# Layer two of a two-layer mixture of experts: the step's two groups of transposes put together inside the second product

## What was changed

In steps 46 to 78 (`inside`), TensorE no longer transposes the next x behind the first product nor the relu values behind the second product. Both groups, x first, now stand between the two halves of the second product of the tile before. ScalarE's copy of the second half of the transposed relu values gets a wait until that second product has ended, since it overwrites the hh half which that product still reads.

```diff
+        def inside(n):
+            return TILES + SOON <= n < TILES + SURE
...
             def round_hidden(n):
                 for half, src in enumerate((b_ta, b_tb)):
                     eng.wait_ge(s_th, 2 * n + half + 1)
+                    if half and inside(n):
+                        eng.wait_ge(s_tile, n + 1)
...
-            def second_product(p_, n):
+            def second_product(p_, n, between=None):
                 for half in range(2):
+                    if half and between:
+                        between()
...
-            def second_of(n):
+            def second_of(n, between=None):
...
-                second_product(place_in[n], n)
+                second_product(place_in[n], n, between)
...
                     first_of(n, {TILES: lambda: rank2(GROUPS - 2), TILES + 2: last_rank}.get(n))
-                    x_transposed(n + 1)
+                    if not inside(n):
+                        x_transposed(n + 1)
...
-                if prev and sure(n - 1):
+                if prev and inside(n):
+                    second_of(n - 1, lambda: (x_transposed(n + 1), hidden_transposed(n)))
+                elif prev and sure(n - 1):
                     second_of(n - 1)
...
-                if now and sure(n):
+                if inside(n):
+                    pass
+                elif now and sure(n):
                     hidden_transposed(n)
```

## What the kernel has to compute

```python
out = np.zeros((N, D), dtype=np.float32)          # N 4608, D 512, E 8, F 1024
for e in range(E):
    mask = e_idx == e
    if not mask.any():
        continue
    h = np.maximum(x[mask] @ w1[e], 0.0)
    ye = h @ w2[e]
    out[mask] = gate_w[mask, None] * eom[mask, e, None] * ye
return out.astype(np.float32)
```

## Where the time went without the edit

| | |
|---|---|
| median of 3 runs | 1434.16 us (1433.61 to 1434.31) |
| profiled execution, its own time | 1437.18 us |
| its span | 1435.4 us |
| PE busy | 1395.2 us (97%) |
| DVE, ACT, POOL busy | 698.4, 534.0, 484.2 us |
| mean granted clock of TensorE | 0.989 |

### Profiler output for the unedited kernel

The page is one execution under the profiler, slowest core; times in us unless marked ns, Lnnn a source line. Parts: engine busy times, 40 slices in busy tenths (PEclk is TensorE's granted clock), DMA queues, the critical chain, the costliest instruction groups (busy, mean ns, idle before and its releaser), DMA issues. The chain is left out here.

```text
span 1435.4 us, 37371 instructions
## 1 busy us (share of the span) xinstructions
PE 1395.2 (97%) x12102; PEld 1181.8 (82%) x12102; DVE 698.4 (49%) x1347; ACT 534.0 (37%) x940; POOL 484.2 (34%) x595
## 2 busy tenths in 40 slices
PE   6999999999999999999999999789999999999997
PEld 6999999998778888888888888668888888888886
DVE  3677677676954233253523235556223455344352
ACT  4666666666333222142422224213112233223231
POOL 2325443444533223233423325333222222222221
PEclk9999999999999999999999999899999999999999
DMA  6545555467253111142411113344112343342211
GB/s 148 124 110 111 99 115 116 106 143 227 70 207 126 38 44 40 43 120 66 156 38 45 39 38 111 75 153 156 47 46 77 121 163 106 99 155 98 97 44 36
DMA packets 150256, 141.82 MB, mean 99 GB/s; under 512 B 97739, under 2 KB 117483, under 8 KB 149552
## 3 DMA queue, kind: packets, MB, share of 16 engines
q1 hardware_dynamic: 121712, 83.87, 20.6%
q0 software_dynamic: 24576, 54.98, 14.2%
q10 hardware_dynamic: 3776, 0.33, 0.2%
HBM read 105.92 MB, written 32.67 MB: 97 GB/s over the span
## 5 line engine op out<-in xcount | busy, mean ns | idle before, releaser
L1765 PE MATMUL bank<-wts,hh 128*128 (+1 forms) x1280 | 328.5, 399 | 0.9 <-ACT hh L890 0.9
L1765 PEld LDWEIGHTS bank<-wts,hh 128*128 128x128 f32 x1280 | 236.3, 190 | 55.0 <-issue 8.8
L1748 PE MATMUL bank<-wts,xh 128*128 (+1 forms) x640 | 259.6, 406 | 9.5 <-issue 7.5
L1750 PE MATMUL bank<-wts,xl 128*128 (+1 forms) x640 | 252.0, 394 | 0.0
L1749 PE MATMUL bank<-wts,xh 128*128 (+1 forms) x640 | 251.1, 392 | 0.0
L890 ACT ACTIVATE hh<-bank 128x512 fp32r<-128x512 f32 x160 | 87.0, 595 | 430.1 <-PE bank L1795 430.0
L1386 DVE TENSOR_SCALAR ys<-bank,pair 128x512 f32<-128x512 f32 x80 | 60.0, 751 | 290.5 <-PE bank L1765 290.4
L1765 PE MATMUL bank<-wts,hl 128*128 (+1 forms) x640 | 172.6, 392 | 0.0
L1376 DVE TENSOR_SCALAR hid<-bank 128x512 f32<-128x512 f32 x80 | 55.2, 690 | 203.1 <-PE bank L1750 202.5
L661 POOL DMA_INDIRECT x_tokens<-ys,pair x43 | 43.7, 1016 | 315.5 <-DVE ys L1386 303.1
L661 POOL DMA_INDIRECT out<-ys,pair x40 | 40.8, 1019 | 323.2 <-DVE ys L1386 303.9
(11 more groups left out here) (276 smaller groups left out, 2075.1 us busy)
## 6 DMA issues: line engine op xcount, KB each, us to landing
raw<-in_moe_w SPq DMA_DIRECT2D x52, 1024.0 KB, 7.2
ks<-in_k SPq DMA_DIRECT2D x64, 128.0 KB, 3.0
qs<-in_q SPq DMA_DIRECT2D x64, 128.0 KB, 3.6
x_tokens<-xo SPq DMA_DIRECT2D x32, 256.0 KB, 5.2
vs<-in_v POOLq DMA_DIRECT2D x58, 128.0 KB, 4.1
wts<-raw POOLq DMA_DIRECT2D x4, 1024.0 KB, 6.8
xin<-x_tokens,pair POOLq DMA_INDIRECT x86, 4.3
bins<-pair,idx POOLq DMA_INDIRECT x83, 3.7
```

What stands on the lines that cost most here:

```text
L1748: eng.matmul(dst[:, :], xh[:, c, :], wh, start=c == 0, stop=False)
L1750: last = eng.matmul(dst[:, :], xl[:, c, :], wh, start=False, stop=c == DC - 1)
L1765: last = eng.matmul(b_y[:, :], h_[:, c, :], wts[:, bass.ds(p_, 1), s_, at:at + D], start=c + m + s_ == 0, stop=c + m == FC)
```

## Timing with the edit

About level: a run takes 0.28% more time than it did.

The changed kernel takes 1438.24 us, the kernel before in the same runs 1433.82 us: a ratio of 1.0028 (95% interval 1.002 to 1.0037), so 4 us slower (2.9 to 5.3 us). The prediction of 1431.8 us (1429.8 to 1434.2) had the wrong sign.

A forecast was written before the change was run, and what follows sets the result against it. TensorE's own instruction stream was taken as the bound, at 12.29 us a step; 0.06 to 0.10 us less in each of 33 steps, 2 to 3 us in all, gave 1431.8 us, between 1429.8 and 1434.2.

The forecast's parts named there:

- One seam less: Layer two: twelve transposes in one group, 0.06 to 0.10 us less in each of 33 steps, 2 to 3 us in all.
- the group of twelve: Transposes of relu values and x in one group: 1.27 us instead of 1.35 us for eight and four apart.
- A slack of 0.8 us at the transposes: Splitting steps: relu ends 8.2 us after the first product began, its transposes come at some 9.0 us, so no stall.
- A miss was priced at its own length, 0.5 us: Splitting steps, about a dozen: missing the margin of 0.8 us would cost about 0.5 us each.
- The strongest way to the other side: Weight pieces shift a little over a microsecond later, about a dozen splitting steps miss the margin: 1438 us; chance slower 0.07.
- The next x has room, and ScalarE's new wait costs nothing: Next x has about 3.5 us for ScalarE copy and VectorE subtraction, 0.7 us each; ScalarE's wait falls in idle time.

## Afterwards

### Why the prediction was wrong

The main cause of the 4 us: in seven steps, those in which the first half of an expert's weights is split, VectorE hands over its half of the relu values late. TensorE's sequencer, the part that issues its instructions, stands at the wait for them: its next entry starts 0.06 us after the relu's end each time. The array, which executes, is hardly held: in two of the seven steps the relu ends 0.06 us before the transposes of its half start, in the other five 0.26 to 0.44 us before. But the sequencer then no longer runs far enough ahead. It issues the twelve matmuls left, reads two registers for the next tile, and TensorE stands idle for 0.17 to 0.97 us ahead of the next first product. Those seven steps take 3.65 us more than seven of the kernel before (12.29 us each), the six behind them 0.47 us more, and the gain of the other 22, about 0.05 us a step, is 1.2 us. That is the 2.9 us by which these 35 steps of the trace, 47 to 81, are longer (433.18 us against 430.27); the runs give 4 us (2.9 to 5.3), and where the rest lies is open.

The cause was shown from both ends. With the registers read ahead of the wait and the relu as late as ever, the kernel took 1433.32 us against 1435.19 us before (ratio 0.9986, where the changed kernel had 1.0028). With the relu taken ahead of VectorE's second weight piece and the registers left alone, it took 1433.68 us (0.9991). With the relu values' transposes moved alone, it took 1440.07 us (1.0034).

- **One seam less, a change between matmuls and transposes, was to save 2 to 3 us: half right.** The steps without a gap take 12.21 or 12.25 us, in the kernel with the early relu all of them 12.25, against 12.29. That is 0.04 to 0.08 us a step, and with the early relu 430.27 - 428.87 = 1.4 us over the 35 steps. The term that was off is the group of twelve: I put it at 1.27 us with its seam, and it takes 1.23 us and a first group of hh matmuls 0.12 us longer than its like, 1.35 us. The first product behind matmuls takes 5.44 us (1097.82 to 1103.26) and behind transposes took 5.57 us (1113.38 to 1118.95); of these 0.13 us the group of twelve gives 0.08 back (1.23 us against 0.79 + 0.36).
- **A slack of 0.8 us at the transposes, hence no stall: the step that failed.** It was wrong in size. I took VectorE's relu from the second of an expert's two splitting steps, 8.2 us behind the start of the first product. In the first splitting step the relu is later; VectorE before, in that step:

```profile
1105.06 4.50 DVE L976 TENSOR_TENSOR wts<-raw,wts 128x2048 f32 x2 [2.21 <-ACT wts L734]
1109.47 0.69 DVE L1376 TENSOR_SCALAR hid<-bank 128x512 f32<-128x512 f32 x1
```

  Its first product started at 1101.09 and its relu ended at 1110.15, 9.06 us later, against the 9.0 us at which I had the transposes ask for it: no slack at all. After the change it is 9.01 us (1097.82 to 1106.83); the change did not shift the pieces. It was also wrong in what was measured: slack at the array does not decide. VectorE and PE after the change, in a step that ends in a gap of 0.24 us:

```profile
1155.63 0.68 DVE L1382 TENSOR_SCALAR hid<-bank 128x512 f32<-128x512 f32 x1
...
1156.15 1.04 PE L1803 MATMUL bank<-cst,hid 128*128 128x128 f32 x8
...
1160.17 0.50 PE L1754 MATMUL bank<-wts,xh 128*128 x1 [0.24 <-issue]
```

  The relu ends at 1156.32 and its transposes start at 1156.59, 0.27 us later; the eight take their usual 1.04 us, and the gap comes all the same. The six second splitting steps behind such a step, with 1.3 to 1.5 us to spare, show no gap.
- **A miss was priced at its own length, 0.5 us: the second fault.** In one of the seven steps the transposes lost only 0.08 us at the wait (1.12 against 1.04 us), and the step still 0.59 us (12.88 against 12.29). What counted was the lead of the sequencer: in six of the seven steps it read the first register 1.73 to 1.76 us ahead of the product (2.32 us in the last, where a third register and a branch follow), instead of 3.04 us in every step from 46 to 78 of the kernel before. The Trainium skill, "Perfetto Trace Analysis", section "Tensor Engine Instruction (MATMUL, LD_WEIGHTS)", has a matmul or a weight load wait for its semaphores in a wait queue while the sequencer goes on to the next instruction. This trace shows a limit to that: the next sequencer entry starts 0.06 us behind the end of a late relu and 0.49 us behind it in undisturbed steps, never ahead of it; with the relu values' transposes moved alone it is 0.06 us in undisturbed steps too.
- **The strongest way to the other side, 1438 us with a chance of 0.07 for slower: the time was met, on a partly wrong ground, so that it fits so well is luck.** It named the splitting steps and 0.5 us each. But the pieces did not come later, seven steps and not a dozen ended in a gap, and the price was the sequencer's.
- **The next x has room, and ScalarE's new wait costs nothing: held.** With x's transposes moved alone the 35 steps take 430.27 us, as before; with the early relu, ScalarE's wait kept, no gap is left.

### What to carry to other kernels

When a busy engine's instructions are put in another order, find the latest of all steps in which each operand is ready, not a typical one, and ask also how far the sequencer then runs ahead: here a wait that was met 0.06 to 0.44 us before its operand was needed still took away the sequencer's lead, and the bill came at the next register reads. Such control work is best put ahead of the wait that can come last; here its time was free there (undisturbed steps took 12.21 or 12.25 us either way). An idle time "issue" that appears once in a few steps, with PE at 97% in both kernels, is the sign to look for.

### What the runs showed of the hardware that was not expected

Reading one register from SBUF holds TensorE's sequencer for 0.30 us (296 to 312 ns over 33 steps). With the check, the place register, two semaphore instructions and the first address, the entries from 1108.96 to 1110.59 take 1.6 us, as long as seven matmuls at their 0.23 us. The Trainium skill, "Runtime: NRT & Kernel Launch", section "Instruction fetch mechanics", gives about 200 ns a register for TENSOR_LOAD, which the page describes as a load from HBM. Here, from SBUF, it is half as much again.

Issuing a matmul took the sequencer about 0.2 us where it first set an address and 0.1 us where it did not, against 0.23 us a matmul in the array, so a lost lead came back slowly: one step after a gap the registers were read 2.3 to 2.6 us ahead, in undisturbed steps 3.0 to 3.2 us.

Twelve transposes in a row are not cheaper than eight and four apart: 1.23 us against 0.79 + 0.36 us until the next matmul starts.
